# Waits inside the output products, low parts and bank waits at the last chunk's start, and another empty step in the third chunk

### What does this kernel compute?

```python
# attention: B, H, S, D = 4, 8, 576, 64 -> x: 2304 tokens x 512
scores = scale * np.matmul(q, k.transpose(0, 1, 3, 2)); scores = np.where(causal, -1e9, scores)
a = softmax(scores); local = np.matmul(a, v)
mem_out = einsum(phi(q), M_prev) / (einsum(phi(q), z_prev) + 1e-6)
x = g * mem_out + (1 - g) * local
# moe: w_in 512 x 2048, w_out 2048 x 512
h = x @ w_in; g = h * sigmoid(h); y = g @ w_out
# moe2: w_in 512 x 1024, w_out 1024 x 512
h = y @ w_in; solu = h * softmax(h); out = layer_norm(solu, g_ln) @ w_out
```

### What does the change do?

`IDLE` of the third chunk gets offsets 2, 10, 18, 30: step 1093 is empty now and step 1114 has a unit; the units between come one step later. `back` takes a list of four values and waits before each inner block for the hidden block that this block reads, where it waited for the last of the four before all. On VectorE the last chunk's low parts of half 0 are issued at the end of step `LASTSTEP - 21` = 1117, ahead of the last two `add_y` of the woven chunks; those of half 1 stay behind the loop. The wait for the banks of the last two woven units moves from the last chunk's first H unit to its first B unit.

```diff
-IDLE = ((18, 28, 30), (11, 20, 29, 31), (2, 18, 30, 31))
+IDLE = ((18, 28, 30), (11, 20, 29, 31), (2, 10, 18, 30))
...
-
-            for half in range(2):
-                for i in range(KC):
-                    x3_low(i, half)
+                if s == LASTSTEP - 21:
+
+                    for i in range(KC):
+                        x3_low(i, 0)
+
+            for i in range(KC):
+                x3_low(i, 1)
...
                 w_ready(unit)
-                pe.wait_ge(g_split, ready)
                 w = wr[:, w_slot(unit)].rearrange("p s (k n) -> p s k n", k=4)
                 i = 0
                 for k in range(4):
+                    pe.wait_ge(g_split, ready[k])
                     for a, g in ((0, gh[k]), (0, gl[k]), (1, gh[k])):
...
-                     h_index(c, 4 * g + 3) + 1)
+                     [h_index(c, 4 * g + k) + 1 for k in range(4)])
...
                     if n >= H3 + 4:
                         pe.wait_ge(gu_done, n - 3)
-                    elif n == H3:
-                        bank_free(NM * NC - 2)
-                        bank_free(NM * NC - 1)
...
                 n = b3_index(g, m, half)
-                if n >= B3 + 4:
+                if n == B3:
+                    bank_free(NM * NC - 2)
+                    bank_free(NM * NC - 1)
+                elif n >= B3 + 4:
...
-                     h3_index(4 * g + 3, half) + 1)
+                     [h3_index(4 * g + k, half) + 1 for k in range(4)])
```

### What did one profiled run look like?

One profiled execution on the slowest core, in us unless ns is written; L12 is line 12 of the kernel. 1 busy time (PEld: TensorE's weight loads), 2 busy tenths in 40 slices (PEclk: granted clock), 3 DMA queues, 4 the chain that ended last, 5 costly groups with the idle time before them and its releaser, 6 DMA issues.

```text
span 851.7 us, 13122 instructions
## 1 busy us (share of the span) xinstructions
PE 814.0 (96%) x4576; PEld 690.8 (81%) x4576; DVE 523.3 (61%) x990; ACT 402.3 (47%) x896; POOL 338.2 (40%) x370
## 2 busy tenths in 40 slices
PE   5777899999999999999999999999999999999997
PEld 4565687877888888888888789999998888888886
DVE  6998766686864756765665341334445666666664
ACT  5887666575655644656545333515201222222222
POOL 6989457666654654655444312313200000000000
PEclk8999999999999999999999999999999999999999
DMA  6622357667566355455443366333300000000001
GB/s 169 174 64 60 135 179 235 212 206 263 180 214 207 120 188 175 120 186 171 150 139 124 125 226 243 124 124 124 99 1 13 26 25 12 25 25 25 25 13 38
DMA packets 67480, 105.63 MB, mean 124 GB/s; under 512 B 29024, under 2 KB 40288, under 8 KB 67168
## 3 DMA queue, kind: packets, MB, share of 16 engines
q1 hardware_dynamic: 67120, 104.85, 37.9%
q10 hardware_dynamic: 304, 0.05, 0.0%
HBM read 83.38 MB, written 21.50 MB: 123 GB/s over the span
## 4 chain that ended last, share of the span: by engine, by line
PE 81%; DVE 8%; DMA 3%; ACT 2%; POOL 2%; SPq 2%; issue 1%; ACTq 0%
PE banks L1445 21%; PE banks L1457 20%; PE banks L1515 12%; PE banks L1587 12%; PE banks L1421 5%; PE banks L1394 4%; PE banks L1349 3%; DVE pt_lo L1089 2%; PE banks L1576 2%; DVE neg_max L1071 1%; SPq L552 1%; DMA wr_raw<-in_w_in 1%; PE banks L1411 1%; PE banks L1366 1%; DVE phi L1048 1%
## 5 line engine op out<-in xcount | busy, mean ns | idle before, releaser
L1457 PE MATMUL banks<-g_hi,wr 128*128 128x512 f32 (+1 forms) x640 | 196.2, 375 | 1.2 <-POOL g_lo L734 0.8
L1457 PEld LDWEIGHTS banks<-g_hi,wr 128*128 128x128 f32 x640 | 118.5, 188 | 16.4 <-issue 1.8
L1445 PE MATMUL banks<-xc_hi,wr 128*128 128x512 f32 x384 | 130.5, 401 | 0.0
L712 POOL TENSOR_SCALAR prob<-prob,inv_sum,gate_all 128x576 f32<-128x576 f32 (+2 forms) x144 | 104.0, 735 | 45.8 <-DVE inv_sum L1082 45.6
L1457 PE MATMUL banks<-g_lo,wr 128*128 128x512 f32 (+1 forms) x320 | 117.6, 368 | 0.0
L730 POOL TENSOR_TENSOR g_lo<-gu,g_hi 128x512 fp32r<-128x512 f32 x48 | 62.8, 1308 | 118.3 <-ACT g_hi L857 118.3
L815 ACT ACTIVATE pt_hi<-banks 128x512 fp32r<-128x512 f32 x144 | 71.2, 518 | 49.3 <-PE banks L1394 47.9
L790 POOL TENSOR_TENSOR st<-st 128x1 f32<-128x1 f32 x18 | 9.9, 551 | 210.2 <-DVE st L1264 210.2
L1089 DVE TENSOR_TENSOR pt_lo<-banks,pt_hi 128x512 fp32r<-128x512 f32 x144 | 81.7, 585 | 14.9 <-ACT pt_hi L815 13.6
L1445 PEld LDWEIGHTS banks<-xc_hi,wr 128*128 128x128 f32 x384 | 72.7, 189 | 14.3
L808 ACT ACTIVATE prob<-banks,neg_max 128x576 f32<-128x576 f32 (+2 forms) x144 | 78.3, 551 | 6.5 <-DVE neg_max L1071 4.6
(11 more groups left out here) (129 smaller groups left out, 1763.1 us busy)
## 6 DMA issues: line engine op xcount, KB each, us to landing
wr<-split_w SPq DMA_DIRECT2D x96, 512.0 KB, 3.4
split_w<-wr SPq DMA_DIRECT2D x32, 512.0 KB, 4.3
k_raw<-in_k_t SPq DMA_DIRECT2D x16, 288.0 KB, 3.1
out<-o SPq DMA_DIRECT2D x18, 256.0 KB, 2.0
q_raw<-in_q_t SPq DMA_DIRECT2D x16, 256.0 KB, 2.7
vm_raw<-in_v_main SPq DMA_DIRECT2D x16, 256.0 KB, 3.2
wr_raw<-in_w_in SPq DMA_DIRECT2D x16, 256.0 KB, 4.2
wr_raw<-in_w_out SPq DMA_DIRECT2D x16, 256.0 KB, 3.7
```

The source lines that it names most:

```text
L712: pool.tensor_scalar(pr, pr, inv_sum[i % 2][:, columns(t, h)], gate, ALU.mult, ALU.mult).then_inc(prob_done, 1)
L1445: mm = pe.matmul(out_bank, w[:, a, k], x[:, k], start=(i == 0), stop=(i == 3 * KC - 1))
L1457: mm = pe.matmul(out_bank, w[:, a, k], g, start=(i == 0), stop=(i == 11))
```

### What were the times without the change?

| | |
|---|---|
| median of 3 runs | 853.33 us (853.19 to 856.32) |
| the profiled execution | 853.52 us, its span 851.7 us |
| PE busy | 814.0 us (96%) |
| PEld, DVE, ACT, POOL busy | 81%, 61%, 47%, 40% |
| granted TensorE clock, mean | 0.993 |
| DMA | 123 GB/s over the span |

### Faster or slower?

The kernel now needs 0.52% less time.

Over 20 runs of each, the changed kernel takes 850.56 us (median; 848.41 to 855.11), the kernel before 855.05 us (853.01 to 859.53). The ratio is 0.9948 with a 95% interval of 0.9936 to 0.9959: 4.4 us less, between 3.5 and 5.5. The forecast was a saving of 3.86 us and 849.5 us, with a range of 848.5 to 851.1.

The account below looks back on a forecast made before the run. TensorE, busy for 96% of the span, was taken as the bound, so only its standstills could be won. The terms 1.76 - 0.6 + 1.1 + 1.6 = 3.86 us, taken off 853.33 us, gave 849.5 us, range 848.5 to 851.1.

Parts of the forecast that it names:

- The step moved away from 1093: Third chunk, step 1093 without its MLP unit: TensorE 2.84 us earlier, no wait at scores(14, 2), about 1.2 us in reserve.
- The step added at 1114: Unit H15 before memory(15, 2) covers the 1.96 us wait for x_t: 3.04 us there, 1.08 us more than today.
- The new lateness at B(3, 0): Third chunk's B(3, 0) waits for H15's low part before its tenth product: 0.6 us given back, bounds 0 and 0.8.
- part 2: back waits for each inner block by itself: 1.1 us gained at the last chunk's B(3, 0), 240 added waits cost nothing.
- part 1: Third chunk's step without an MLP unit moves from 1114 to 1093: 1.76 us earlier at B(3, 0), 0.6 given back.
- The waits for each block: Waits in back: 1.1 us gained at the last chunk's B(3, 0), bounds 0.9 and 1.15; 240 added waits cost 0.
- The rival with 16 to 34 ns for each wait: Added waits cost sequencer time: saving gone from 16 ns each, 0.5% slower from 34 ns; chance 0.04.
- The last chunk's start: Last chunk's first product no longer waits for add_y and x_lo: gain 1.6 us, bounds 1.2 and 1.6.
- The rival that something else holds it: Bank wait or x3_low isn't what holds the last chunk's start: 1.6 us fewer saved, 851.1 us; chance 0.05.
- The sum: All terms for the whole kernel: 1.76 - 0.6 + 1.1 + 1.6 = 3.86 us saved, giving 849.5 us.
- (a): Rival: the wait at H15 doesn't come or is smaller, or neighbours gain: saving 4.0 to 4.5 us; chance 0.22.

Follow-up runs that it names:

- e6: Changed kernel with ScalarE's g_high of the third chunk's H15 issued ahead of the two half_up; ratio to the kernel before 0.9936 (0.9909 to 0.9963).
- e1: Kernel before with only the third chunk's empty steps moved (offsets 2, 10, 18, 30); ratio to before 1.0005 (0.9978 to 1.0031).
- e2: Kernel before with only the wait for each inner block in back; ratio to before 1.0004 (0.9975 to 1.0033).
- e5: Changed kernel with the block's wait before every product of back, 640 more waits; 849.76 us, ratio to before 0.9944 (0.9920 to 0.9968).
- e3: Kernel before with only half 0's low parts ahead of the last two adds and bank waits at the first B unit; ratio to before 0.9986 (0.9961 to 1.0011).
- e10: Kernel before with half 0's low parts ahead of the last two adds, bank waits left in place; 445.20 us from step 1093's entry to the end.
- e11: Kernel before with only the bank waits moved to the last chunk's first B unit; 444.13 us from step 1093's entry to the end.
- e8: The changed kernel executed again, unedited; entry to step 1093 at 410.16 us, ratio to before 0.9952 (0.9930 to 0.9974).
- e7: e6 plus VectorE's add of B(3, 1) half 1 put ahead of the rest of the first tile's normalisation; ratio to before 0.9931 (0.9910 to 0.9952).

### Why was the prediction right, and where it fell short?

**The step moved away from 1093**: forecast 2.84 us earlier and no wait at scores(14, 2). No wait, as forecast; TensorE reached it 3.46 us after the value product, 0.05 us from the forecast 3.41.

**The step added at 1114**: forecast 3.04 us from the last value product to the memory product, measured 3.03 (480.16 to 483.19), in place of 1.96.

**The new lateness at B(3, 0)**: forecast g_high 2.2 to 2.3 us after H15's last product, 0.45 to 0.6 us of waiting, 0.6 us given back with the restart. Measured: g_high at 2.33 us, 0.53 us of waiting, 0.66 us given back (the unit's first to last product 3.24 us instead of 2.58). The term was right, and e6 shows that its reason, the two half_up in front, was too. e1 shows what it would be without part 2: 2.72 us. The moved step pays only together with the block waits; the sum in the prediction took this in, by starting part 1's lateness from the ninth product.

**The waits for each block**: forecast 1.1 us from one place and nothing for 240 more waits. Measured 1.09 (e2, with the clock taken out; the step itself is 0.17 us instead of 1.15), and nothing for the 640 further ones (e5). The rival with 16 to 34 ns for each wait, and with it the figure that the Trainium skill gives for a sequencer's read of a semaphore (Advanced Engine Details and Errata, Miscellaneous Facts), does not describe a met wait that a weight load carries: by the page's 50 ns, e5's 640 would have cost an estimated 32 us.

**The last chunk's start**: forecast 1.6, measured 1.57 (after) and 1.55 (e3). The rival that something else holds it falls; e10 and e11 show the two releases one behind the other.

**The sum** was 3.86 us; what the same clock gives in the two traces is 3.70. The missing 0.16 us are 0.05 us ahead of B(3, 0), whose first product comes 1.71 us earlier and not 1.76 (77.95 us from the entry instead of 79.66), 0.06 us more inside B(3, 0), and 0.03 us at the last chunk's start; the rest is rounding.

**What was missing** is the step that took the one trace of before for all executions: "The profiled execution took 853.52 us (span 851.7 us), the median of the runs is 853.33 us; they agree to 0.2 us, so the saving is taken off either". Four of six traces with this hole also pay 1.59 us for the clock behind it, and the trace at hand was one of those that don't. The prediction costed the hole at its own length. With the fall in four of six, the mean saving would be an estimated 3.70 + 1.06 = 4.8 us; measured are 4.4 (3.5 to 5.5). That the fall makes up the difference between 3.7 and 4.4 fits, but the interval of the times contains both, so it is not shown. The chances leaned the wrong way: 0.70 lay within 0.5%, and the ratio came out at 0.52%, on the edge. If the fall carried it there, the rival that was missing was this one, and not (a), a smaller wait at H15: that wait came as forecast.

The number 849.5 us was right to 1.1 us in part by luck. The median of before moved from 853.33 to 855.05 us with more runs, and the saving was larger than forecast; the two misses have opposite signs. From the later median the forecast saving gives 851.2 us, just outside the range. A microsecond or more of either kernel's time is decided ahead of step 1093, where the entry ran from 405.96 to 415.42 us over all traces without regard to the edits. The clock goes with much of that: from 55 to 95 us of the span its mean was 0.96 in the traces of before and e5 (entry at 407.56 and 405.96 us), and 0.83 and 0.79 in those of e8 and e3, the two latest (410.16 and 415.42 us). What lowers it there was not looked into.

### What carries over to other kernels?

Where the busiest engine stands still, list every release that comes after its due time at that place, not the last alone: an edit alone may be worth nothing (e11) or a loss of 0.9 us (e1), and the same edit beside its partner is worth about 1 us (1.22 us of hole in e10 against 0.23 with both; 1.71 us won by the moved step less 0.66 inside B(3, 0)). A unit of work can be moved into a hole if what it produces isn't needed at once; when it is, let the consumer start on the parts that are ready, as met waits on weight loads cost nothing that 640 of them could show. And read more than one trace of before: a hole of one or two microseconds can cost about twice its length when the clock falls at it (1.96 and 1.6 us here), and one trace may not show it.

### What did the runs show of the hardware?

- The granted clock of TensorE fell to 0.50 (1.2 GHz) at a hole of 1.4 to 2.8 us behind short products, in six of eight traces, at a price of 1.6 us; a hole of 1.73 us between full products never did this in six traces. Between 95 and 840 us of 14 traces no fall stood anywhere but at a hole of 1.4 us or more.
- 640 met semaphore waits more on TensorE's weight loads changed nothing (440.44 us against 440.44, good to 0.1 us).
- After a product that had to wait, the next one comes late: 0.25 us instead of 0.173 at 384 columns, 0.34 instead of 0.23 at 512 in the changed kernel (487.26 to 487.60).
- The profile's "issue" before a product with several waits was a wait for VectorE's add (e7), 0.58 us long (0.75 less 0.17).
